# Order of VectorE and TensorE work in some slots of the first tile of a fused recurrence and two-layer MLP kernel

**Profiler page.** The page is one execution under the profiler, slowest core; times in us unless marked ns, Lnnn a source line. Parts: engine busy times, 40 slices in busy tenths (PEclk is TensorE's granted clock), DMA queues, the critical chain, the costliest instruction groups (busy, mean ns, idle before and its releaser), DMA issues.

```text
span 991.5 us, 22374 instructions
## 1 busy us (share of the span) xinstructions
PE 977.9 (99%) x9722; PEld 802.2 (81%) x9722; DVE 590.7 (60%) x919; ACT 502.4 (51%) x896; POOL 49.1 (5%) x44
## 2 busy tenths in 40 slices
PE   8999999999999999999999999999999999999998
PEld 6789997888787888888888888888888888888886
DVE  6788878888888887978443545333334334333332
ACT  3655545443544545353556766455444445544443
POOL 6940000000000000000000000000000000000000
PEclk9999999999999999999999999999999999999999
DMA  8732302122220222022050000000000001000000
GB/s 310 246 116 88 97 27 110 48 97 81 98 81 1 82 97 80 13 101 73 26 191 34 32 32 1 32 33 1 32 32 32 17 16 32 33 1 0 32 1 32
DMA packets 24833, 61.67 MB, mean 62 GB/s; under 512 B 2464, under 2 KB 7200, under 8 KB 24736
## 3 DMA queue, kind: packets, MB, share of 16 engines
q1 hardware_dynamic: 24736, 60.25, 17.2%
HBM read 50.80 MB, written 9.44 MB: 61 GB/s over the span
## 4 chain that ended last, share of the span: by engine, by line
PE 93%; DVE 4%; issue 1%; DMA 1%; ACT 0%; SPq 0%; ACTq 0%; DVEq 0%
PE down_banks L698 41%; PE work_banks L698 29%; PE first_up_bank L698 21%; DVE att L1261 2%; DMA att<-kT_dram 1%; PE work_banks L813 1%; PE work_banks L893 1%; DVE ynat L1386 0%; DVE ynat L1383 0%; DVE att L1273 0%; DVE work_banks L1273 0%; DVE att L1243 0%; DVE g_lo L1424 0%; DVE scratch L1448 0%; DVE att L1322 0%
## 5 line engine op out<-in xcount | busy, mean ns | idle before, releaser
L698 PE MATMUL down_banks<-g_hi,wout_lo 128*128 128x512 f32 (+1 forms) x624 | 244.6, 392 | 0.1
L698 PE MATMUL down_banks<-g_hi,wout_hi 128*128 128x512 f32 (+1 forms) x624 | 235.6, 378 | 0.0
L698 PE MATMUL down_banks<-g_lo,wout_hi 128*128 128x512 f32 (+1 forms) x624 | 235.0, 377 | 0.0
L1424 DVE TENSOR_TENSOR g_lo<-scratch,g_hi 128x512 fp32r<-128x512 f32 (+1 forms) x192 | 128.2, 668 | 111.5 <-ACT g_hi L1012 111.3
L1012 ACT CAST g_hi<-scratch 128x512 fp32r<-128x512 f32 (+1 forms) x192 | 116.0, 604 | 96.4 <-PE down_banks L698 72.3
L1112 ACT ACTIVATE scratch<-first_up_bank,consts 128x512 f32<-128x512 f32 (+1 forms) x88 | 57.1, 649 | 195.0 <-PE first_up_bank L698 108.1
L698 PEld LDWEIGHTS down_banks<-g_hi,wout_lo 128*128 128x128 f32 x624 | 117.4, 188 | 27.0 <-DVE g_lo L1424 0.8
L698 PEld LDWEIGHTS down_banks<-g_hi,wout_hi 128*128 128x128 f32 x624 | 117.4, 188 | 23.7
L698 PEld LDWEIGHTS down_banks<-g_lo,wout_hi 128*128 128x128 f32 x624 | 117.6, 188 | 20.7
L1519 DVE SCALAR_TENSOR_TENSOR scratch<-scratch,work_banks 128x512 f32<-128x512 f32 x72 | 49.5, 688 | 133.2 <-ACT scratch L1184 133.2
L698 PE MATMUL first_up_bank<-x_hi,win_lo 128*128 128x512 f32 (+1 forms) x336 | 127.8, 380 | 0.4 <-DVE x_lo L1429 0.2
(11 more groups left out here) (128 smaller groups left out, 1146.4 us busy)
## 6 DMA issues: line engine op xcount, KB each, us to landing
att<-rT_dram SPq DMA_DIRECT2D x12, 512.0 KB, 3.6
att<-kT_dram SPq DMA_DIRECT2D x12, 512.0 KB, 4.5
att<-wT_dram SPq DMA_DIRECT2D x12, 512.0 KB, 6.0
r_nat<-rN_dram SPq DMA_DIRECT2D x12, 384.0 KB, 4.5
k_nat<-kN_dram SPq DMA_DIRECT2D x12, 384.0 KB, 4.9
att<-vN_dram SPq DMA_DIRECT2D x12, 384.0 KB, 5.9
x_dram<-r_nat SPq DMA_DIRECT2D x18, 256.0 KB, 2.3
ynat<-x_dram SPq DMA_DIRECT2D x6, 768.0 KB, 4.2
```

Of the source, the lines that this page charges most:

```text
L698: return nc.tensor.matmul(out, lhsT, rhs, start=start, stop=stop, **kw)
L1424: nc.vector.tensor_tensor(g_of(g_lo, F), sum_of(F), g_of(g_hi, F).bitcast(F32), ALU.subtract).then_inc(glo_ready, 1)
```

**Old kernel.**

| | before |
| --- | --- |
| median of 3 runs | 990.77 us (990.56 to 992.07) |
| profiled execution | 993.32 us, its span 991.5 us |
| TensorE (PE) busy | 977.9 us, 99% |
| VectorE (DVE) busy | 590.7 us, 60% |
| ScalarE (ACT) busy | 502.4 us, 51% |
| GpSimd (POOL) busy | 49.1 us, 5% |
| share of PE in the chain that ended last | 93% (DVE 4%, issue 1%, DMA 1%) |

**Task.**

```python
state = np.zeros((B, H, D, D))                       # B 4, H 8, D 48, S 768 steps
for t in range(S):
    kt, vt, rt, wt = k[:, :, t], v[:, :, t], r[:, :, t], w[:, :, t]
    cur = einsum('bhd,bhe->bhde', u[None] * kt, vt)
    y[:, :, t] = einsum('bhd,bhde->bhe', rt, state + cur)
    state = wt[:, :, :, None] * state + einsum('bhd,bhe->bhde', kt, vt)
x = y.transpose(0, 2, 1, 3).reshape(B * S, H * D)    # 3072 x 384
h = x @ w_in                                         # to 2048
g = where(h >= 1, h, where(h <= -1, 0, (h + 1) ** 2 / 4))
x = g @ w_out                                        # back to 384
h = x @ w2_in
out = where(h > 0, h, exp(min(h, 0)) - 1) @ w2_out
```

**Patch.** In slots 1 and 7 VectorE does the sum of the activation before the update. In slots 1, 7, 9 and 16 the next decays are made one slot later, behind the row's output and the low part of g. In slots 13 and 20 TensorE does the state step of the row begun in the slot before ahead of the pair products. Nothing else differs.

```diff
+SUM_AHEAD = 1, 7
+DECAYS_A_SLOT_LATER = 1, 7, 9, 16
+STATE_AHEAD = 13, 20
@@ tensor engine
             def first_tile_slot(F):
                 up(F)
+                if F in STATE_AHEAD:
+                    for k, b in rows_begun(F - 1):
+                        state_step(k, b)
                 if (level := level_at(F)) is not None:
                     pair_products(*level)
                 if F == 0:
@@
                 for k, b in rows_begun(F - 2):
                     turn_x(k, b)
-                for k, b in rows_begun(F - 1):
-                    state_step(k, b)
+                if F not in STATE_AHEAD:
+                    for k, b in rows_begun(F - 1):
+                        state_step(k, b)
                 for k, b in rows_begun(F):
                     turn_k(k, b)
@@ vector engine
                     output(k, b)
                 if F:
                     lo_of_g(F - 1)
+                if F - 1 in DECAYS_A_SLOT_LATER:
+                    next_decays(*level_at(F - 1))
                 if level is not None:
                     mask(*level)
+                if F in SUM_AHEAD:
+                    sum_with_q(F)
+                if level is not None:
                     update(*level)
-                sum_with_q(F)
+                if F not in SUM_AHEAD:
+                    sum_with_q(F)
                 for k, b in rows_begun(F - 2):
                     x_lo_of(k, b)
                 for k, b in rows_begun(F - 1):
                     if k > 0:
                         next_state(k, b)
-                if level is not None:
+                if level is not None and F not in DECAYS_A_SLOT_LATER:
                     next_decays(*level)
```

**After the run.** Run time stayed within half a per cent, down by 0.22%.

| | before | after |
| --- | --- | --- |
| median of 22 runs | 990.77 us (988.52 to 996.63) | 988.58 us (986.95 to 994.17) |
| ratio of the times | | 0.9978, 95% interval 0.9968 to 0.9988 |
| profiled execution | 993.32 us, span 991.5 us | 988.76 us, span 986.9 us |
| TensorE busy | 977.9 us | 975.1 us |
| VectorE busy | 590.7 us | 589.6 us |

The kernel became about 2.2 us faster (0.12 to 0.32%). The two profiled spans differ by 4.6 us, and that is not the size of the effect: the two executions stood 2.69 us apart before the first changed slot began, in code that the change leaves alone.

What follows compares the result with a forecast made beforehand. TensorE was taken to bound the kernel, so only its gaps could be won. The terms 0.62 + 0.51 + 0.85 + 0.22 + 0.05 - 0.3 gave 1.95 us gained of 990.77: 988.8 us forecast, range 988.0 to 990.2.

Steps and rivals of the forecast that it cites:

- Slot 10: TensorE's 1.04 us wait for the row's output behind decays of 1.11 us; output able to start earlier, 0.85 us gained.
- Slot 7 and the gap of slot 9: TensorE's 0.51 us wait for the low part of g goes, with the sum ahead and the decays behind it.
- Slot 1 and the gap of slot 3: TensorE's 0.62 us wait for the low part of g goes, with the sum ahead and the decays behind it.
- Slot 13: The state step ahead of the pair products fills TensorE's gap there, 0.22 us gained.
- Slot 16: Later decays give 0.05 us, since the row's products end only just before the output starts.
- Slot 20: State step ahead closes a 0.21 us gap, but later products delay the next chunk's loads; 0.3 us net loss.
- The way to the other side: TensorE arrives earlier but slot 23's load, queued behind other transfers, does not; most gain becomes waiting there, for 991.2 us.

**Why the prediction was right in its total, and where its terms were off.**

I forecast 988.8 us, range 988.0 to 990.2; 988.58 us was measured, a gain of 2.19 us (ratio 0.9978, interval 0.9968 to 0.9988) where 1.95 was forecast. The total was right. Two of its terms were not.

- **The main cause of the gain is the late decays of slots 1, 7 and 9.** I expected the gain where decays of about 1.1 us stood in VectorE's queue ahead of the low part of g or of the row's output that TensorE waited for. With all decays back in their own slots, and everything else of the change kept, the gain vanished: the ratio to before went from 0.9978 to 1.0012 (1.0000 to 1.0023), and TensorE's gaps in slots 3, 9 and 10 were 1.19, 0.53 and 1.05 us again (0.62, 0.51 and 1.04 before the change; 0.33, none and 0.18 after). The traces show this more cleanly than the median, which is also raised by a lower mean granted clock in 9 of those 10 executions: slots 3 to 11 took 30.64 us with the decays back, 30.68 before and 29.07 after the change, all at a granted clock of 1.00.
- **Slot 10, right.** The row's output can begin when its products end; 0.85 us was forecast, the gap shrank by 0.86, and slots 9 to 11 took 0.97 us less. The decays, made later, fell into time in which VectorE had waited for products (0.94 us idle before the next mask before the change, 0.38 after it).
- **Slot 7 and the gap of slot 9, right in size, wrong in the reason.** The gap of 0.51 us went. I gave the early sum, which lets ScalarE cast while VectorE updates, as a condition; with the sums put back behind the update, slots 3 to 9 still took 19.78 us against 19.72 with them ahead and 20.36 before the change. The late decays do it alone there.
- **Slot 1 and the gap of slot 3, mis-sized: 0.62 us forecast, 0.29 measured in the trace of the changed kernel.** Here the early sum helps: with it behind the update VectorE idled 0.44 us for ScalarE's cast, and the gap was 0.52 us. But the sum ahead moves the update by some 0.4 us, to where GpSimd starts a subtraction. In the changed kernel's trace the update then took 2.07 us; with only slot 20's state step put back, which leaves slot 1 as it is, it took 1.22 us, the gap was gone and slots 0 to 3 took 9.69 us instead of 10.41. I had taken the update's length as fixed.
- **Slot 13, right.** The state step fills the wait for the output; 0.22 us was forecast, slots 11 to 14 took 0.30 us less, within 0.01 us the same in all five traces with this part. No run took it back alone.
- **Slot 16, next to nothing, as forecast (0.05):** the gap in slot 17 stayed 0.18 us.
- **Slot 20, the chain right, the size not: a net loss of 0.3 us forecast, 0.75 measured in that trace.** The state step ahead of the products moves the next state and with it the issue of the next chunk's k load from 6.00 us after the slot's start to 6.36 or 6.37, in each of three traces. That is the forecast step, at 0.37 us. The other 0.4 us is the landing of the load, which took 6.5 us in the changed kernel and 6.1 in the trace before: I had counted the 6.1 as fixed, and slot 23 waited 1.17 us. In two more runs with the same slot 20 it took 5.3 and 5.4 us, and slots 18 to 24 took 22.16 and 22.26 us instead of 23.34, less than the 22.59 before the change. With the next state made ahead of the mask, so that the load is issued 3.15 us into the slot, there was no wait and these slots took 21.97 us. With the state step put back behind the products they took 22.18 us, again without a wait, at a landing time of 5.6 us.
- **The way to the other side that I named did not come.** It was that the load would not move with an earlier TensorE, so that the gain would turn into waiting in slot 23. The issue kept its distance to slot 20's start in three traces in which that slot began at 106.32, 109.09 and 110.90 us.

Added up, the traced stretches from slot 0 to slot 24 were 1.36 us shorter, not 1.95: the two terms that were too kind came to 0.33 and 0.45 us, and slots 3 to 11 gave some 0.25 more than their terms, the first matmul after a gap being slow as well (0.22 us to the next instead of 0.12). From slot 24 to the end of the first tile the changed kernel's trace was another 0.59 us shorter, 28.35 us against 28.94, and no edit lies there: before, TensorE stopped in slot 24 for 0.65 us without a wait that the profile shows, after it in slot 25 for 0.42 us. That the median came closer to the forecast than the edited slots of this trace do is within what single executions vary by: between landing times of 5.3 and 6.5 us alone, slots 18 to 24 went from 22.16 to 23.34 us. So the closeness of the total is in part luck, and whether the state step ahead in slot 20 is worth having stays open: against the kernel with it behind (22.18 us) it saved 0.02 us at a landing time of 5.3 us, and by the times of issue it costs about 0.37 us from a landing time of 5.8 us on (an estimate); in time its removal was not told from the changed kernel (ratio 0.9964, interval 0.9947 to 0.9980).

**What to carry to other kernels.**

When an engine with spare time stands before the bottleneck in the chain, look at what its queue holds ahead of the result that is waited for: work whose own reader comes a slot later can be moved behind it for nothing, as the decays were. Before moving work ahead on the bottleneck, follow what it pushes back to the next load that depends on it; 0.37 us later on a load with no slack is 0.37 us on the end. Where two executions of the same code differ by more than the effect, compare stretches between fixed points of the two traces instead of spans.

**What the runs showed that I had not expected.**

**VectorE and GpSimd hold each other up, and who does varies.** Slot 1's update and a pair of GpSimd subtractions begin at the same moment in two traces. Timelines of DVE and POOL, changed kernel:

```profile
37.76 2.07 DVE L1268 TENSOR_TENSOR att<-att 128x1024 f32<-128x1024 f32 x1
```

```profile
37.74 2.95 POOL L640 TENSOR_TENSOR wout_lo<-state_area,wout_hi 128x384 fp32r<-128x384 f32 x2
```

The same with slot 20's state step behind the products, which leaves slot 1 as it is:

```profile
38.61 1.22 DVE L1268 TENSOR_TENSOR att<-att 128x1024 f32<-128x1024 f32 x1
```

```profile
38.60 3.49 POOL L640 TENSOR_TENSOR wout_lo<-state_area,wout_hi 128x384 fp32r<-128x384 f32 x2
```

The first update is 0.85 us longer than the second, and the second pair is 0.54 us longer than the first. The pairs hide what the single subtractions show: the second one of the changed kernel and the first one of the other.

```profile
38.71 1.99 POOL L640 TENSOR_TENSOR wout_lo<-state_area,wout_hi 128x384 fp32r<-128x384 f32 x1
```

```profile
38.60 2.12 POOL L640 TENSOR_TENSOR wout_lo<-state_area,wout_hi 128x384 fp32r<-128x384 f32 x1
```

The subtraction just ahead took 1.02 us in both. In the changed kernel the first subtraction of the pair was through 0.97 us later (the second began at 38.71), the update took 2.07 us, and the second subtraction, begun during it, 1.99. In the other the update took its 1.22 us and the first subtraction 2.12. So GpSimd is held up in both, and what varies is whether it or VectorE goes first. The Trainium skill, page "SBUF — State Buffer", section "SBUF: two separate sides", says that VectorE operations with two SBUF inputs and GpSimd operations that read SBUF share a port pair which whoever starts first holds for its whole instruction. These rows agree with that: of two overlapping instructions one keeps its length and the other grows by about what was left of the first. Which one started first cannot be read from them: GpSimd's record begins 0.02 us ahead of VectorE's in one and 0.01 us ahead in the other, and by the durations VectorE went first in the second all the same. The same happens to the update of slot 0, which took 1.22 to 2.09 us in the six traces without any edit there.

**TensorE stops for reasons that no wait explains, and its clock can fall behind them.** From 20 to 155 us the six traces have stops put down to issue of 0.18 to 1.33 us. Their lengths and most of their places change from trace to trace, but one stands at the same matmul of slot 24 in four of the six, for 0.26 to 0.80 us; before the change:

```profile
128.32 0.41 PE L698 MATMUL work_banks<-att 64*64 64x32 f32 x10 [0.65 <-issue]
```

What causes them is not shown. In the run with the next state first there were stops of 1.26 us (at 27.7 us) and 0.99 us (at 41.2 us). Stretches of that kernel: length, PE, PEld, DVE, ACT and POOL busy, granted clock, DMA share, GB/s.

```profile
28.00:31.00 3.00, 3.00 (x79) 2.91 (x74) 1.83 (x4) 0.00 (x0) 3.00 (x4) 0.59 0.46 153
...
38.00:40.00 2.00, 1.63 (x74) 1.39 (x73) 2.00 (x3) 1.69 (x5) 1.57 (x2) 1.00 0.95 353
40.00:42.00 2.00, 1.01 (x18) 0.83 (x17) 2.00 (x5) 0.73 (x4) 0.97 (x1) 1.00 0.94 308
...
43.00:44.00 1.00, 1.00 (x13) 0.78 (x14) 0.78 (x3) 0.71 (x4) 1.00 (x2) 0.50 0.24 89
44.00:45.00 1.00, 1.00 (x14) 0.91 (x11) 0.70 (x2) 1.00 (x5) 1.00 (x1) 0.50 0.08 24
45.00:46.00 1.00, 1.00 (x8) 1.00 (x7) 0.19 (x1) 0.78 (x2) 1.00 (x2) 0.70 0.62 181
```

Behind each of these two the granted clock fell to its lower level, 1.2 GHz, for part of the next microseconds. Slots 0 to 3 took 11.82 us in that execution against 9.69 in another with the same code there, which is as much as the whole change is worth. In the other five traces the granted clock was 1.00 in every stretch up to 980 us, also behind a stop of 1.33 us (at 22.6 us, with the two sums back behind the update), so a stop of this length alone does not decide it.

How often the clock falls weighs on the medians. Of 22 executions of the changed kernel 6 had a mean granted clock below 1.0, of 27 of the kernel before 11, of 10 with the decays back in their slots 9. The kernel before took 991.42 us at the median at 1.0 and 993.29 below, a difference almost as large as the effect of the change. Whether TensorE's gaps themselves make the falls more frequent, so that closing them gives more than their length, no run here separates.
